# Head pairs summed by GpSimd in SBUF, outputs of the last head from two buffers into two PSUM banks, and another order of work in a turn

### Which function is being tuned?

```python
def _attn_ref(q, k, v, centroids):          # B, H, S, D = 2, 8, 768, 64
    ...
    mask = q_assign[:, :, :, None] == k_assign[:, :, None, :]      # nearest of 16 centroids
    scores = scale * np.matmul(q, k.transpose(0, 1, 3, 2))
    scores = np.where(mask, scores, -1000000000.0)
    scores = scores - np.max(scores, axis=-1, keepdims=True)
    attn = np.exp(scores)
    attn = attn / (np.sum(attn, axis=-1, keepdims=True) + 1e-09)
    return np.matmul(attn, v).astype(np.float32)

def reference(**kwargs):
    ...
    attn_out = _attn_ref(**attn_kwargs)
    x = np.ascontiguousarray(attn_out.transpose(0, 2, 1, 3)).reshape(B * S, H * D)
    x = _moe_ref(x=x, **moe_kwargs)          # greedy routing, 8 experts of 192 tokens
    return _moe2_ref(x=x, **moe2_kwargs)     # 4 dense experts, mixed by domain_probs
```

### What does the change do?

`ps_o` is now copied whole to `oT[u]` by ScalarE for every head. A DMA of the SyncE queue moves the far 64 partitions of it into `oT_far[u]`, and GpSimd adds the two into `oT_pair[u]`. The sum is gone from VectorE, and `ps_o` is free as soon as ScalarE has copied it. GpSimd's sum of the first half stands ahead of `low_piece(later, 1)`, on whose end `parts(later)` waits; the DMA of the first half stands ahead of `parts(later)` in the SyncE queue, that of the second behind it. The lists of a turn are reordered on TensorE, ScalarE and VectorE. For the last head, the first output of batch 1 goes to another PSUM bank (`ps_s[0]`), and the last turn of TensorE and ScalarE is written out in an order of its own.

```diff
@@ sync
+            def far_half(at, u):
+                if not live(at) or is_last(at):
+                    return
+                n, h, b = at
+                sp.wait_ge(oT_done, 2 * n + u + 1)
+                near_, far = slice(b * D, (b + 1) * D), slice((1 - b) * D, (2 - b) * D)
+                sp.dma_start(oT_far[u][near_, :], oT[u][far, :]).then_inc(far_in[u], 16)
             def turn(h, b):
...
+                far_half(now, 0)
                 parts(later)
+                far_half(now, 1)
@@ gpsimd
+            def halves_sum(at, u):
...
+                pool.wait_ge(far_in[u], 16 * (n + 1))
+                at_least(pool, bt_full, 2 * h + u - 1)
+                g.tensor_tensor(oT_pair[u][rows_b, :], oT[u][rows_b, :], oT_far[u][rows_b, :],
+                                ALU.add).then_inc(o_summed, 1)
             def turn(h, b):
...
                     hi_piece(later, 0)
+                    hi_piece(later, 1)
                     low_piece(later, 0)
-                    hi_piece(later, 1)
+                halves_sum(now, 0)
+                if ahead:
                     low_piece(later, 1)
                     split_values(later)
+                halves_sum(now, 1)
@@ scalar, take_oT
-                    s.copy(oT_far[u][b * D:(b + 1) * D, :], ps_o[(1 - b) * D:(2 - b) * D, 0:HC]).then_inc(oT_done, 1)
+                s.copy(oT[u][:], ps_o[:, 0:HC]).then_inc(oT_done, 1)
@@ scalar, turn
                 exp_tile(now, 5)
-                hi_half(now, 4, 1)
                 if not opening:
                     copy_tr(later, 0)
                 hi_half(now, 5, 0)
+                hi_half(now, 4, 1)
                 exp_tile(soon, 0)
-                hi_half(now, 5, 1)
                 if not opening:
                     copy_tr(later, 1)
+                hi_half(now, 5, 1)
                 hi_half(soon, 0, 0)
+                take_oT(now, 0)
                 exp_tile(soon, 1)
                 hi_half(soon, 0, 1)
-                take_oT(now, 0)
...
@@ vector
-            def halves_sum(at, u):
...
-                v_.tensor_tensor(oT_pair[u][rows_b, :], ps_o[rows_b, 0:HC], oT_far[u][rows_b, :],
-                                 ALU.add).then_inc(o_summed, 1)
@@ vector, turn
                 lo_half(now, 5, 1)
+                pair_out(past, 1)
                 lo_half(soon, 0, 0)
+                row_scale(now)
                 max_tile(soon, 2)
...
@@ tensor, values
-                    if isinstance(n, int) and U > 2 * (NHEAD - 2):
-                        pe.wait_ge(oT_done, U)
-                    else:
-                        at_least(pe, o_summed, U)
+                    at_least(pe, oT_done, U)
@@ tensor, turn
-                tr_probs(now, 4, 1)
                 if not opening:
                     tr_rows(later, 0)
+                tr_probs(now, 4, 1)
                 tr_probs(now, 5, 0)
                 scores(soon, 1)
...
+                values(now, 0, 1)
                 tr_probs(now, 5, 1)
-                values(now, 0, 1)
                 tr_probs(soon, 0, 0)
+                pair_turned(past, 1)
                 scores(soon, 2)
+                last_turned(now, 0)
                 tr_probs(soon, 0, 1)
-                pair_turned(past, 1)
-                scores(soon, 3)
-                last_turned(now, 0)
-                tr_probs(soon, 1, 0)
-                tr_probs(soon, 1, 1)
                 if not opening:
                     clusters(later)
+                tr_probs(soon, 1, 0)
+                scores(soon, 3)
+                tr_probs(soon, 1, 1)
+                values(now, 1, 0)
+                tr_probs(soon, 2, 0)
+                pair_turned(now, 0)
+                values(now, 1, 1)
+                tr_own(later)
                 scores(soon, 4)
...
                 scores(soon, 5)
+                values(soon, 0, 0)
                 tr_probs(soon, 3, 1)
-                values(soon, 0, 0)
                 tr_probs(soon, 4, 0)
                 scores(later, 0)
@@ tensor, last_turned
-                pe.wait_ge(x_done, PAIRS + 2 * b + u)
+                pe.wait_ge(x_done, PAIRS + 2 if b == 1 else PAIRS + u)
```

More of the change, by code:

```diff
@@ L269, in clustered_attention_two_moes @@
         oT_done = sem("oT_done")
+        far_in = [sem(f"far_in{i}") for i in range(2)]
         o_summed = sem("o_summed")
@@ L371, in tr_columns, with last_rows @@
             return slice(4 * P * c, 4 * P * c + TR_TILES[c] * P)
+        def last_rows(b, u):
+            return ps_s[0][:, 0, :] if (b, u) == (1, 0) else ps_m
         def is_last(at):
@@ L422, in parts @@
                         sp.dma_start(dst.bitcast(F32), src.bitcast(F32)).then_inc(parts_in[b], 16)
+            def far_half(at, u):
[5 more added lines that the diff above has]
+                sp.dma_start(oT_far[u][near_, :], oT[u][far, :]).then_inc(far_in[u], 16)
             def turn(h, b):
-                later, after = near(h, b, 2), near(h, b + 1, 2)
+                now, later, after = near(h, b, 0), near(h, b, 2), near(h, b + 1, 2)
                 opening = is_second(later[0])
@@ L621, in split_values @@
                                 ALU.subtract).then_inc(v_split, 1)
+            def halves_sum(at, u):
+                if not live(at) or is_last(at):
+                    return
+                n, h, b = at
+                rows_b = slice(b * D, (b + 1) * D)
+                if u == 0:
+                    pool.wait_ge(qk_split, 2 * n + 5)
+                elif u == 1:
+                    pool.wait_ge(v_split, n + 3)
+                pool.wait_ge(far_in[u], 16 * (n + 1))
+                at_least(pool, bt_full, 2 * h + u - 1)
+                g.tensor_tensor(oT_pair[u][rows_b, :], oT[u][rows_b, :], oT_far[u][rows_b, :],
+                                ALU.add).then_inc(o_summed, 1)
+                pool.wait_ge(o_summed, 2 * n + u + 1)
             def turn(h, b):
@@ L813, in take_oT @@
                     return
-                n, h, b = at
-                U = 2 * n + u
+                U = 2 * at[0] + u
                 act.wait_ge(pv_full, U + 1)
[L817 to L820, removed]
-                else:
-                    at_least(act, o_summed, U - 1)
-                    s.copy(oT_far[u][b * D:(b + 1) * D, :], ps_o[(1 - b) * D:(2 - b) * D, 0:HC]).then_inc(oT_done, 1)
+                if not is_last(at):
+                    at_least(act, o_summed, U - 1)
+                elif at[2] == 0:
+                    act.wait_ge(o_summed, U - 1)
+                else:
+                    act.wait_ge(bt_full, PAIRS + u + 1)
+                s.copy(oT[u][:], ps_o[:, 0:HC]).then_inc(oT_done, 1)
             def turn(h, b):
@@ L832, in turn @@
                 hi_half(now, 5, 0)
+                hi_half(now, 4, 1)
                 exp_tile(soon, 0)
-                hi_half(now, 5, 1)
                 if not opening:
                     copy_tr(later, 1)
+                hi_half(now, 5, 1)
                 hi_half(soon, 0, 0)
+                take_oT(now, 0)
                 exp_tile(soon, 1)
                 hi_half(soon, 0, 1)
-                take_oT(now, 0)
+                hi_half(soon, 1, 0)
                 exp_tile(soon, 2)
-                hi_half(soon, 1, 0)
                 hi_half(soon, 1, 1)
+                hi_half(soon, 2, 0)
                 exp_tile(soon, 3)
-                hi_half(soon, 2, 0)
+                take_oT(now, 1)
+                copy_own_q(later)
+                hi_half(soon, 3, 0)
                 hi_half(soon, 2, 1)
                 exp_tile(soon, 4)
-                take_oT(now, 1)
-                hi_half(soon, 3, 0)
                 copy_far_k(later)
-                copy_own_q(later)
                 hi_half(soon, 3, 1)
@@ L880, in _ @@
             turn(H - 1, 0)
-            turn(H - 1, 1)
+            last = near(H - 1, 1, 0)
+            exp_tile(last, 5)
+            hi_half(last, 4, 1)
+            hi_half(last, 5, 0)
+            take_oT(last, 0)
+            hi_half(last, 5, 1)
+            take_oT(last, 1)
             def x_high(gr, k):
@@ L1104, in last_out @@
                 v_.tensor_tensor(X[:, t0:t0 + HALF, h * XC:(h + 1) * XC],
-                                 ps_m[:, 0:HALF * XC].rearrange("p (j c) -> p j c", c=XC),
+                                 last_rows(b, u)[:, 0:HALF * XC].rearrange("p (j c) -> p j c", c=XC),
                                  spread(rden[:, b, u * HALF:(u + 1) * HALF], 2, [P, HALF, XC]), ALU.mult).then_inc(x_done, 1)
@@ L1126, in turn @@
                     own_ones(later)
+                last_out(now, 0)
                 lo_half(soon, 0, 1)
[L1128 to L1132, removed]
                 if not opening:
                     own_hits(later)
-                max_tile(soon, 4)
-                lo_half(soon, 2, 0)
+                lo_half(soon, 1, 0)
+                max_tile(soon, 3)
                 if not opening:
                     own_ones(later)
-                row_scale(now)
-                last_out(now, 0)
```

(40 more changed lines are left out.)

### What did one profiled run look like?

The page is one execution under the profiler, slowest core; times in us unless marked ns, Lnnn a source line. Parts: engine busy times, 40 slices in busy tenths (PEclk is TensorE's granted clock), DMA queues, the critical chain, the costliest instruction groups (busy, mean ns, idle before and its releaser), DMA issues.

```text
span 1011.4 us, 17817 instructions
## 1 busy us (share of the span) xinstructions
PE 985.9 (97%) x6445; PEld 906.1 (90%) x6445; DVE 617.8 (61%) x1349; ACT 436.7 (43%) x827; POOL 431.6 (43%) x364
## 2 busy tenths in 40 slices
PE   7999999999989999999999999999999999999997
PEld 7888888888878999999999889999889998899996
DVE  5898988898867455556045445554486554455543
ACT  5988888888821111113342332322343323333220
POOL 5323232333401111112456757656567765575552
PEclk9999999999999999999999999999999999999999
DMA  7354534443255555557722122122122321221201
GB/s 172 90 118 95 117 93 111 99 109 78 47 127 188 178 183 183 183 183 226 226 82 84 42 84 76 50 84 65 61 63 84 125 84 43 84 72 54 84 1 63
DMA packets 110512, 105.91 MB, mean 105 GB/s; under 512 B 43344, under 2 KB 78192, under 8 KB 110448
## 3 DMA queue, kind: packets, MB, share of 16 engines
q1 hardware_dynamic: 107776, 98.05, 33.8%
q0 software_dynamic: 2288, 6.36, 1.9%
q10 hardware_dynamic: 384, 0.62, 0.2%
HBM read 79.82 MB, written 6.32 MB: 85 GB/s over the span
## 4 chain that ended last, share of the span: by engine, by line
PE 78%; DVE 9%; issue 4%; DMA 4%; ACT 3%; POOL 1%; DVEq 0%; SPq 0%; ACTq 0%; POOLq 0%
PE ps_y L1656 10%; PE ps_y L1655 10%; PE ps_y L1654 10%; PE ps_h L1656 7%; PE ps_h L1654 7%; PE ps_h L1655 7%; PE ps_h L1681 6%; PE ps_y L1696 6%; PE ps_t L1531 4%; PE ps_o L1548 2%; DVE neg_max L1053 2%; PE ps_o L1549 2%; DVE p_lo L1062 2%; PE ps_s L1518 2%; DMA w_sum<-in_moe_w_dram 1%
## 5 line engine op out<-in xcount | busy, mean ns | idle before, releaser
L690 POOL TENSOR_TENSOR w_lo<-w_sum,w_hi 128x1792 fp32r<-128x1792 f32 x32 | 129.8, 4079 | 62.3 <-ACT w_hi L896 62.3
L1656 PE MATMUL ps_y<-b_lo,h_hi 128*128 128x512 f32 x384 | 149.7, 390 | 0.0
L1655 PE MATMUL ps_y<-b_hi,h_lo 128*128 128x512 f32 x384 | 149.7, 390 | 0.0
L1654 PE MATMUL ps_y<-b_hi,h_hi 128*128 128x512 f32 x384 | 149.4, 389 | 0.0
L1447 DVE SCALAR_TENSOR_TENSOR Y<-ps_y,ids_all,Y 128x512 f32<-128x512 f32 x84 | 63.0, 750 | 134.9 <-PE ps_y L1656 134.9
L1654 PE MATMUL ps_h<-x_hi,w_hi 128*128 128x384 f32 x384 | 128.6, 335 | 0.0
L1656 PE MATMUL ps_h<-x_lo,w_hi 128*128 128x384 f32 x384 | 128.5, 335 | 0.0
L1655 PE MATMUL ps_h<-x_hi,w_lo 128*128 128x384 f32 x384 | 128.4, 334 | 0.0
L696 POOL TENSOR_TENSOR b_lo<-b_raw,b_hi 128x2048 fp32r<-128x2048 f32 x16 | 74.0, 4628 | 114.6 <-ACT b_hi L903 114.6
L1062 DVE TENSOR_TENSOR p_lo<-ps_t,p_hi 128x384 fp32r<-128x384 f32 x192 | 103.4, 550 | 27.0 <-ACT p_hi L808 26.4
L808 ACT CAST p_hi<-ps_t 128x384 fp32r<-128x384 f32 x192 | 88.4, 481 | 20.1 <-PE ps_t L1531 19.3
(11 more groups left out here) (233 smaller groups left out, 2116.8 us busy)
## 6 DMA issues: line engine op xcount, KB each, us to landing
w_sum<-in_moe_w_dram SPq DMA_DIRECT2D x64, 256.0 KB, 3.1
b_raw<-in_moe_w_dram SPq DMA_DIRECT2D x16, 1024.0 KB, 5.1
raw_a<-in_moe_w_dram SPq DMA_DIRECT2D x8, 1024.0 KB, 5.6
raw_b<-in_moe_w_dram SPq DMA_DIRECT2D x8, 1024.0 KB, 8.0
odd_a<-in_moe_w_dram SPq DMA_DIRECT2D x8, 1024.0 KB, 6.6
odd_b<-in_moe_w_dram SPq DMA_DIRECT2D x8, 1024.0 KB, 7.9
khhT<-qkT_hi SPq DMA_DIRECT2D x32, 192.0 KB, 3.2
raw_qk<-in_k_dram SPq DMA_DIRECT2D x16, 192.0 KB, 3.2
```

Source lines behind the costliest of these rows:

```text
L690: g.tensor_tensor(w_lo[t][:], w_sum[t][:, 1:8], w_hi[t][:].bitcast(F32), ALU.subtract).then_inc(wlo_done[t], 1)
L1654: t_.matmul(dst, w_hi, x_hi, start=first, stop=False)
L1655: t_.matmul(dst, w_lo, x_hi, start=False, stop=False)
L1656: return t_.matmul(dst, w_hi, x_lo, start=False, stop=last)
```

### How long did it take before?

| What | us |
|---|---|
| time, median of 3 (lowest, highest) | 1013.06 (1012.6, 1013.16) |
| the profiled execution's own time, and its span | 1013.19, 1011.4 |
| busy PE, DVE, ACT, POOL over the whole span | 985.9, 617.8, 436.7, 431.6 |
| end of attention (last `X<-ps_m`, start + duration) | 292.08 + 0.38 |
| two turns in steady state (the same `neg_max` in the chain of waits at 153.28 and at 187.46) | 34.18, so 17.1 a turn |

### What was predicted before the run?

The prediction took the longer chain through GpSimd's second low piece and the six copies to bound each attention turn, making TensorE wait: 1013.1 + 5 over 14 turns - 0.7 for the last head, about 1017 us, range 1004 to 1022.

### What happened to the run time?

The edit cost 0.97% of the run time.

The changed kernel takes 1023.02 us (1021.91 to 1023.49), against 1013.07 us before: ratio 1.0097, interval 1.0084 to 1.0109, so it is slower by about 10 us. The profiled execution took 1023.49 us with a span of 1021.7 us. Attention, counted to the end of the routing's sum that reads its last output, ends at 303.6 us in place of 292.7, and what follows takes as long as before within 0.6 us.

What follows compares the result with a forecast made beforehand.

Steps and rivals of the forecast that it cites:

- The slack and the steady turns: Last scores of each turn: 3.2 us slack gone, low piece 3.3 to 3.8 us later, TensorE waits 0.1 to 0.6.
- fourteen equal turns: Attention: the wait at each turn's last scores, over 14 turns, adds 1.4 to 8 us, likeliest 5.
- The tail: Last head: its value products no longer wait behind a turned block, which gives back about 0.7 us.
- VectorE's relief: Attention turns: two sums, 1.1 us a turn, leave VectorE; alone 0.3 to 0.5 us shorter, but not seen.
- The strongest way to the other side: Far half lands well under 2 us, output copy comes earlier, slack holds: 0.5 us a turn saved, 1005 us; faster 0.37.

### Why was the prediction half right?

The changed kernel had been forecast slower, 1017 us with a range of 1004 to 1022, and it took 1023.0 us. Direction (forecast with a chance of 0.47) and cause hold; the size does not, and the time lies 1 us beyond the range. The step that failed is the product of a steady wait and 14 turns: it gave 5 us, and the turns cost 12.0.

The main cause is the place of one GpSimd instruction. The change puts the sum of the first output half, and the DMA that it needs, ahead of the second low piece of the next keys and queries. Six copies wait for that piece, and the last scores of the turn wait for the copies. With the low piece put ahead of the sum and nothing else altered, the kernel took 1007.8 us in place of 1023.0. Conversely, the kernel before, with an idle sum and DMA put into that place, took 1042.2 us in place of 1012.7.

- **The slack and the steady turns: right, in part by luck.** The prediction gave 3.2 us of slack, a DMA of the far half of 2.0 to 2.5 us, a sum of 1.0 us, and a wait of 0.1 to 0.6 us beyond the old turn, likeliest 0.35. The first DMA landed after 2.1 us and the sum took 1.00 us. The nine steady turns grew from 17.04 to 17.43 us, 0.39 each. But TensorE waits 1.0 us a turn for the copies, more than the 0.1 to 0.6 that were forecast. Against the kernel with the low piece first, whose turns take 16.7 us and where TensorE is idle for 0.3 us at that place anyway, the wait costs 0.7 us a turn; the 0.3 us that the move of the sum gives back, which the prediction took as not seen, brings the growth down to 0.39. Two errors of opposite sign met in the right figure.
- **The term that was too small: fourteen equal turns.** I multiplied the wait of one steady turn by 14 and got 5 us. Two turns near the start, with their idle times at 80 to 104 us, took 20.4 and 21.0 us and cost 7.5 us more than before; all other turns together cost 4.5. In those two, the copies landed after 5.4 and 6.2 us in place of 4.3, TensorE sat idle for 2.0 and 3.1 us, and its granted clock over the stretches fell to 0.88 and 0.91. Filling TensorE's wait with idle matmuls kept the clock at 1.00 and gave back about 4 us (1018.7 us); the copies of that run were not late, so it took away both causes at once. Before the change the same stretches had slack and a clock of 1.00, and a last copy that landed after 4.9 us there held up nobody. Without slack, a late DMA is paid in full, and here half clock came on top. An estimate from these rows: the two waits exceed the usual 1.0 us by 3.1 us together, and the missing share of the clock is 1.7 us (0.12 of 14 us) and 1.6 us (0.09 of 18 us), so 6.4 us, where the two turns exceed two steady ones by 6.5. Each trace shows one execution. That the loss recurs follows from the times: the four runs of the changed kernel took 1021.9 to 1023.5 us, the four with idle matmuls 1017.8 to 1019.4; in which turns it falls there, no trace shows.
- **The tail: right in direction, and larger.** I gave the last head 0.7 us. From the start of the copy of its first output (batch 1) to the end of the routing's last sum, both kernels take 5.8 us, and the second copy stands 3.6 us behind the first in both. The gain lies ahead of that. From the first maximum of the last turn (`neg_max` at 268.20 us before, 280.74 after) to the same end it is 24.5 us before and 22.9 after. With the new lists and the low piece first it is 23.3 us, with the old lists and the new sum 24.5, so the new lists are worth 1.3 us there.
- **VectorE's relief: right in size, wrong as unseen.** I put it at 0.3 to 0.5 us a turn by itself, lost behind the wait. With the low piece first, turns took 16.7 us against 17.04, and with the old order 16.6, so 0.3 to 0.5 us, ratios 0.9949 and 0.9959.
- **The strongest way to the other side** was named as a far half landing well under 2 us. That never happened; it landed after 2.0 us at best. What made the kernel faster (1007.8 us) was not a quicker DMA but taking it out of the chain.

What stays open is why the copies landed late in just those two turns. The traces point to the program's own loading, which no run tested. In both turns a packet of 16 KB of the instruction queue starts while the copies are under way, at 78.80 and 99.72 us, 1.8 and 2.4 us after the issue of the last copy; the nine steady turns have none. With idle matmuls in the wait the same two packets start at 68.81 and 83.72 us, outside the copies, and the copies landed after 4.3 us. From 30 us on, the eight traces hold 112 last copies. In six of them such a packet starts within 2.4 us of the issue, and these landed after 4.7 to 6.2 us; none of the others took over 4.6. The kernel before has one of the six, in a turn with slack; these are lines of its DMA view from 78 to 92 us, packets and MB of the queue first:

```profile
q8 instruction: 1, 0.02, 0.6%
...
qT<-qkT_lo SPq DMA_DIRECT2D x1, 192.0 KB, 4.9
```

### What carries over to other kernels?

Work moved to an engine with idle time still takes a place in that engine's order. Ask what the instruction behind it feeds, and add up that whole chain (wait for the DMA, the work, the next issue, the landing) against the slack that the last consumer has. Put the producer of a long DMA chain first and the work that nobody waits for behind it: here one swap made 10 us slower into 5 us faster. When the slack is spent, don't multiply one steady turn: count that late transfers are now paid in full and may cost TensorE its clock (here two turns took 6.5 us more than two steady ones).

### What did the runs show of the hardware?

- The copy of 96 KB between partitions of SBUF landed 2.1 us after its issue when the queue was empty, and 3.8 to 4.1 us in the steady turns when it was issued 0.7 us behind the last of the six copies of 192 KB, with loads behind it (2.0 us when issued 2.6 us behind it); the medians of the six grow along the row, from 2.9 to 4.2 us. The Trainium skill, in "DMA: Bandwidth & Descriptors", section "Anatomy of one DMA — SWDGE (gpsimd) path", fits a fixed part of about 2.0 us and bytes over 436 GB/s, for another way of issuing; for 96 KB that would be an estimate of 2.2 us. The trace agrees within 0.1 us for the empty queue.
- After TensorE had been idle for 2.0 us it worked at its usual pace for about 1.2 us, with matmuls started 0.18 us apart. Then they started 0.31 to 0.47 us apart for about 3 us, and then came back to the usual pace. These lines are from the timeline of the changed kernel, and the last is its stretch at half clock (columns as above):

```profile
82.59 0.44 PE L1546 MATMUL ps_s<-kcT,qcT 80*128 80x384 f32 x1 [1.99 <-ACT probs L830]
...
85.48 0.52 PE L1547 MATMUL ps_s<-khhT,qT 128*128 128x384 f32 x1
85.81 0.52 PE L1546 MATMUL ps_s<-kcT,qcT 80*128 80x384 f32 x1
86.12 0.52 PE L1547 MATMUL ps_s<-khhT,qT 128*128 128x384 f32 x1
...
87.19 0.33 PE L1574 MATMUL ps_o<-p_lo,v_rows 128*128 128x384 f32 x1
87.36 0.34 PE L1573 MATMUL ps_o<-p_hi,v_rows 128*128 128x384 f32 x1
...
83.80:87.10 3.30, 3.30 (x15) 3.20 (x14) 2.02 (x4) 2.38 (x5) 1.07 (x2) 0.50 0.00 1
```

The exp named as the releaser is not what these scores wait for: in a steady turn they start while it still runs. They start 0.2 us after the last copy has landed, here as there. A granted clock of 0.50 is 1.2 GHz in place of 2.4. The second slow turn has the same from 104.3 to 107.6 us, after 3.1 us of idle time. The Trainium skill, in "TensorE: Matmul & The Clock Gate", section "What's actually happening", says that the throttled clock is the default and that activity releases it. The trace agrees: two levels, and a return to full pace once TensorE is busy again. Waits of 1.0 us a turn in the steady turns left the clock at 1.00.
- A small operation on VectorE between two SBUF tiles took longer where GpSimd worked beside it. `den<-row_sum`, 128x6, took 0.16 us in some places and 0.80 in others in the kernel before, the latter while GpSimd split the values (143.86 us, the split from 143.71); with the new lists its mean fell from 482 to 238 ns (120 to 260 us), while the 128x192 product on `hit_c` rose from 358 to 686 ns (0.94 us at 149.34, beside GpSimd's low piece at 149.33). That one engine holds the other up is read from these coincidences; no run separates them.
